# Hash bits of two attention heads: the small second terms stacked in the rows for one matmul, and the first pair's preparation rearranged

### Which function is being tuned?

```python
# q, k, v: (2, 8, 768, 64); proj: (64, 6)
q_bits = (np.einsum('bhsd,dk->bhsk', q, proj) > 0)
k_bits = (np.einsum('bhsd,dk->bhsk', k, proj) > 0)
q_bucket = np.sum(q_bits * powers, axis=-1)
k_bucket = np.sum(k_bits * powers, axis=-1)
mask = q_bucket[:, :, :, None] == k_bucket[:, :, None, :]
scores = scale * np.matmul(q, k.transpose(0, 1, 3, 2))
scores = np.where(mask, scores, -1e9)
attn = np.exp(scores - np.max(scores, axis=-1, keepdims=True))
attn = attn / (np.sum(attn, axis=-1, keepdims=True) + 1e-09)
x = np.matmul(attn, v)             # 1536 tokens x 512 after the heads are laid side by side
g = mish(x @ w_in); x = g @ w_out  # w_in 512 x 2048
...                                # 8 experts, 512 x 1024 each, weights P from 8 balancing rounds
out += P[:, e:e + 1] * (np.maximum(x @ w1[e], 0.0) @ w2[e])
```

### What was edited?

For pairs 1 to 7, SyncE copies the rests of q of both heads into one tile `t_q` (head 0 in rows 0 to 63, head 1 in rows 64 to 127), and the rests' counterparts for k into `t_k`. GpSimd makes two stacked weights, `pq_both` and `pk_both`, once. A chunk of bits is then three matmuls: one for each head and one for both heads' remaining terms. The copies of k wait for the bits of the pair before, and the first load of the mish weights, whose tile now shares its place with `t_q` and `t_k`, waits for the last bits.

In pair 0 the bits stay at four matmuls a chunk. There q is loaded in 64 rows only, `p_raw` and `consts` are loaded from ScalarE's queue, ScalarE rounds the projection instead of GpSimd, six of TensorE's 26 filling transposes come after the bits of q, five are added after those of k, and the first scores wait for the first of the two k masks only.

```diff
--- before.py
+++ after.py
@@ -72,6 +72,11 @@
     q_raw = nc.alloc_sbuf_tensor_at("q_raw", [P, 2, S], F32, offset=shared.w_hi_at)
     k_raw = nc.alloc_sbuf_tensor_at("k_raw", [P, 2, S], F32, offset=shared.w_hi_at + 8 * S)
 
+
+    t_q = nc.alloc_sbuf_tensor_at("t_q", [P, 2, S], F32R, offset=shared.w_lo_at)
+    t_k = nc.alloc_sbuf_tensor_at("t_k", [P, S], F32R, offset=shared.w_lo_at + 8 * S)
+    pq_both = nc.alloc_sbuf_tensor_at("pq_both", [P, P], F32R, offset=shared.w_lo_at + 12 * S)
+    pk_both = nc.alloc_sbuf_tensor_at("pk_both", [P, P], F32R, offset=shared.w_lo_at + 12 * S + 4 * P)
     w_raw = nc.alloc_sbuf_tensor_at("w_raw", [P, 4, 2 * NC], F32, offset=shared.w_lo_at)
 
     shared.heads_at = nc.sbuf_base
...
@@ -164,10 +173,9 @@
             sp.dma_start(v_sb[:, h % 4, :, :].rearrange("p t d -> p (t d)"), v_p[h, :, :])\
               .then_inc(v_loaded[(h // 2) % 2], 16)
 
-        sp.dma_start(q_raw[:, 0, :], q_t[0, :, :]).then_inc(first_loaded[0], 16)
-        sp.dma_start(q_raw[:, 1, :], q_t[1, :, :]).then_inc(first_loaded[1], 16)
-        sp.dma_start(p_raw[:, :, :], proj_rows).then_inc(consts_loaded, 16)
-        sp.dma_start(consts[:, :], mask_consts).then_inc(consts_loaded, 16)
+
+        sp.dma_start(q_raw[0:D, 0, :], q_t[0, 0:D, :]).then_inc(first_loaded[0], 16)
+        sp.dma_start(q_raw[0:D, 1, :], q_t[1, 0:D, :]).then_inc(first_loaded[1], 16)
         sp.dma_start(k_raw[:, 0, :], k_t[0, :, :]).then_inc(first_loaded[2], 16)
         sp.dma_start(k_raw[:, 1, :], k_t[1, :, :]).then_inc(first_loaded[3], 16)
 
@@ -182,8 +190,15 @@
 
             sp.wait_ge(head_parts, 4 * h + 1)
             sp.dma_start(as_f32(q_mask[0:D, h % 4, :]), as_f32(q_st[0:D, h % 4, :])).then_inc(q_copied[h % 4], 16)
+            half = slice(h % 2 * D, h % 2 * D + D)
+            sp.dma_start(as_f32(t_q[half, h // 2 % 2, :]), as_f32(q_st[0:D, h % 4, :]))\
+              .then_inc(t_q_copied[h // 2 % 2], 16)
+            sp.wait_ge(head_parts, 4 * h + 4)
+            if h >= 4 and h % 2 == 0:
+
+                sp.wait_ge(items_ready, bits_item(h // 2 - 1, 1) + 1)
+            sp.dma_start(as_f32(t_k[half, :]), as_f32(k_mask[0:D, h % 4, :])).then_inc(t_k_copied, 16)
             if h + 2 < BH:
-                sp.wait_ge(head_parts, 4 * h + 4)
                 load_qk(h + 2, [heads_loaded[h % 2]] * 2)
             if h % 2 == 1 and h >= 5:
 
@@ -196,6 +211,8 @@
                 sp.dma_start(as_f32(k_mask[D:P, h % 4, :]), as_f32(k_mask[D:P, h % 4 - 1, :])).then_inc(k_copied, 16)
 
         sp.wait_ge(head_parts, 4 * BH)
+
+        sp.wait_ge(items_ready, bits_item(PAIRS - 1, 1) + 1)
         for u in range(4):
             sp.dma_start(w_raw[:, u, :], slices[u, :, :]).then_inc(first_slices[u], 16)
 
@@ -207,16 +224,13 @@
         pool.wait_ge(proj_ready, 2)
         pool.affine_select(out=ident[:, :], in_=ident[:, :], compare_op=ALU.not_equal, fill=1.0,
                            base=0, pattern=[[-1, P]], channel_multiplier=1).then_inc(proj_ready, 1)
-        pool.wait_ge(consts_loaded, 32)
-        round_high(pool, pq_hi[:, :, :], p_raw[:, :, :], one[:, :]).then_inc(proj_ready, 1)
-        round_high(pool, pk_st[:, :, :], p_raw[:, :, :], one[:, :]).then_inc(proj_ready, 1)
-        pool.wait_ge(proj_ready, 5)
+        pool.wait_ge(proj_highs, 1)
         pool.tensor_tensor(pq_lo[:, :, :], p_raw[:, :, :], as_f32(pq_hi[:, :, :]), ALU.subtract)\
             .then_inc(proj_ready, 1)
-        pool.wait_ge(proj_ready, 6)
+        pool.wait_ge(proj_highs, 2)
+        pool.wait_ge(proj_ready, 4)
         pool.tensor_tensor(pk_st[D:P, :, :], p_raw[D:P, :, :], as_f32(pk_st[D:P, :, :]), ALU.subtract)\
             .then_inc(proj_ready, 1)
-        round_high(pool, pk_top[0:D, :, :], p_raw[0:D, :, :], one[0:D, :]).then_inc(proj_ready, 1)
 
         def split(h):
             slot, raw = h % 4, h % 2
@@ -240,7 +254,16 @@
             pool.tensor_tensor(x_slice(x_lo, pair), o_norm[:, :], as_f32(x_slice(x_hi, pair)),
                                ALU.subtract).then_inc(x_lo_ready, 1)
 
-        pool.wait_ge(proj_ready, 8)
+        pool.wait_ge(proj_ready, 5)
+        pool.wait_ge(proj_highs, 3)
+
+        for i, (dst, src) in enumerate(((pq_both, pq_lo), (pk_both, pq_hi))):
+            for j in range(2):
+                rows = slice(j * D, j * D + D)
+                if i + j:
+                    pool.wait_ge(both_made, 2 * i + j)
+                round_high(pool, dst[rows, :], as_f32(src[rows, j, :]), one[rows, :]).then_inc(both_made, 1)
+        pool.wait_ge(both_made, 4)
         for pair in range(1, PAIRS):
             if pair >= 3:
                 x_low(pair - 3)
@@ -266,11 +289,13 @@
                 if h >= 2:
                     pe.wait_ge(q_copied[h % 4], 16 * ((h - 2) // 4 + 1))
                 pe.wait_ge(q_masked, h + 1)
-                if pair == 0:
+                if pair >= 1 and side == 1:
+                    pe.wait_ge(k_copied, 16 * pair)
+                if m == 0:
+
                     pe.wait_ge(k_masked, 1)
-                elif side == 1:
-                    pe.wait_ge(k_copied, 16 * pair)
-                pe.wait_ge(items_used, bits_item(pair, 1) + 1)
+                else:
+                    pe.wait_ge(items_used, bits_item(pair, 1) + 1)
             pe.wait_ge(items_used, item - 1)
             q_cols = slice(t * P, (t + 1) * P)
             for c in range(2):
@@ -287,6 +312,11 @@
                 pe.wait_ge(first_lows, 2 + 2 * side)
             else:
                 pe.wait_ge(head_parts, 4 * (2 * pair + 1) + 4)
+                pe.wait_ge(both_made, 4)
+                if side == 0:
+                    pe.wait_ge(t_q_copied[pair % 2], 32 * ((pair + 1) // 2))
+                else:
+                    pe.wait_ge(t_k_copied, 32 * pair)
             if item >= 2:
                 pe.wait_ge(items_used, item - 1)
             for c in range(2):
@@ -294,12 +324,18 @@
                 parts = []
                 for j in range(2):
                     slot = (2 * pair + j) % 4
-                    if side == 0:
+                    if pair >= 1:
+                        parts += [(pq_hi[:, j, :], q_st[:, slot, cols]) if side == 0 else
+                                  (pk_st[:, j, :], k_hi[:, slot, cols])]
+                    elif side == 0:
                         parts += [(pq_hi[:, j, :], q_st[:, slot, cols]), (pq_lo[:, j, :], q_st[:, slot, cols])]
                     else:
                         parts += [(pk_st[:, j, :], k_hi[:, slot, cols]), (pk_top[:, j, :], k_mask[:, slot, cols])]
+                if pair >= 1:
+                    parts += [(pq_both[:, :], t_q[:, pair % 2, cols]) if side == 0 else (pk_both[:, :], t_k[:, cols])]
                 for i, (w, x) in enumerate(parts):
-                    last = pe.matmul(score_ps[item % 2][:, c, 0:HS], w, x, start=(i == 0), stop=(i == 3))
+                    last = pe.matmul(score_ps[item % 2][:, c, 0:HS], w, x, start=(i == 0),
+                                     stop=(i == len(parts) - 1))
             last.then_inc(items_ready, 1)
 
         def turn(n):
@@ -356,13 +392,19 @@
                 bits(pair + 1, 1)
 
         pe.wait_ge(proj_ready, 3)
-        for _ in range(26):
+
+        for _ in range(20):
             pe.transpose(turn_ps[0][:, 0:P], ident[:, :], ident[:, :])
-        pe.wait_ge(proj_ready, 7)
+        pe.wait_ge(proj_ready, 4)
         bits(0, 0)
-        pe.wait_ge(proj_ready, 8)
+        for _ in range(6):
+            pe.transpose(turn_ps[0][:, 0:P], ident[:, :], ident[:, :])
+        pe.wait_ge(proj_ready, 5)
+        pe.wait_ge(proj_highs, 3)
         pe.wait_ge(cleared, 2)
         bits(0, 1)
+        for _ in range(5):
+            pe.transpose(turn_ps[0][:, 0:P], ident[:, :], ident[:, :])
         scores(0)
         scores(1)
         for n in range(STEPS):
@@ -465,7 +507,7 @@
         dve.memset(shared.ones[:, :], 1.0).then_inc(shared.ones_ready, 1)
         for h in range(2):
             dve.wait_ge(first_highs, h + 1)
-            dve.tensor_tensor(q_st[D:P, h, :], q_raw[D:P, h, :], as_f32(q_st[D:P, h, :]), ALU.subtract)\
+            dve.tensor_tensor(q_st[D:P, h, :], q_raw[0:D, h, :], as_f32(q_st[0:D, h, :]), ALU.subtract)\
                .then_inc(first_lows, 1)
         for h in range(2):
             dve.wait_ge(first_highs, h + 3)
@@ -557,11 +599,19 @@
                 query_mask(pair + 1)
 
 
+        act.dma_start(p_raw[:, :, :], proj_rows).then_inc(consts_loaded, 16)
+        act.dma_start(consts[:, :], mask_consts).then_inc(consts_loaded, 16)
         act.preload_act_table_set("natural_log_exp_and_others")
-        for i, (dst, src) in enumerate(((q_st, q_raw), (k_hi, k_raw))):
+        for i, (dst, src, rows) in enumerate(((q_st, q_raw, D), (k_hi, k_raw, P))):
             for h in range(2):
                 act.wait_ge(first_loaded[2 * i + h], 16)
-                act.activation(dst[:, h, :], src[:, h, :], ACT.Copy).then_inc(first_highs, 1)
```

(11 more changed lines are left out.)

### Where does the old version spend its time?

The page is one execution under the profiler, slowest core; times in us unless marked ns, Lnnn a source line. Parts: engine busy times, 40 slices in busy tenths (PEclk is TensorE's granted clock), DMA queues, the critical chain, the costliest instruction groups (busy, mean ns, idle before and its releaser), DMA issues.

```text
span 1516.2 us, 19783 instructions
## 1 busy us (share of the span) xinstructions
PE 1504.1 (99%) x7737; PEld 1301.0 (86%) x7737; DVE 704.9 (46%) x1248; ACT 555.7 (37%) x1031; POOL 561.5 (37%) x419
## 2 busy tenths in 40 slices
PE   7999999999999999999999999999999999999999
PEld 7777777888888888899889998899889998899888
DVE  7677774111122367644444544445444444444444
ACT  6776776444454332234222232222322312223221
POOL 5553554444443434324043151431523315224040
PEclk9999999999999999999999999999999999999999
DMA  4232222322321201011010110101101101011011
GB/s 160 79 99 96 79 77 90 119 97 95 96 95 50 66 7 56 1 56 49 8 56 1 56 57 0 56 8 49 56 1 56 33 24 56 1 56 49 8 37 62
DMA packets 36061, 83.21 MB, mean 55 GB/s; under 512 B 4288, under 2 KB 6464, under 8 KB 35968
## 3 DMA queue, kind: packets, MB, share of 16 engines
q1 hardware_dynamic: 35968, 81.94, 16.8%
HBM read 74.65 MB, written 3.15 MB: 51 GB/s over the span
## 4 chain that ended last, share of the span: by engine, by line
PE 98%; DVE 1%; POOL 0%; DMA 0%; ACT 0%; issue 0%; SPq 0%; ACTq 0%
PE ps L1011 12%; PE ps L1012 12%; PE ps L1010 11%; PE wide_ps L942 10%; PE wide_ps L944 10%; PE wide_ps L943 10%; PE ps L312 5%; PE ps L327 5%; PE wide_ps L599 3%; PE ps L652 3%; PE wide_ps L598 3%; PE ps L651 3%; PE wide_ps L600 3%; PE ps L653 3%; PE wide_ps L279 2%; PE wide_ps L280 2%
## 5 line engine op out<-in xcount | busy, mean ns | idle before, releaser
L1012 PE MATMUL ps<-w_lo,ge_hi 128*128 128x512 f32 x768 | 300.2, 391 | 0.0
L1011 PE MATMUL ps<-w_hi,ge_lo 128*128 128x512 f32 x768 | 300.0, 391 | 0.0
L1010 PE MATMUL ps<-w_hi,ge_hi 128*128 128x512 f32 x768 | 299.5, 390 | 0.0
L889 POOL TENSOR_TENSOR w_lo<-stage_a,w_hi 128x512 fp32r<-128x512 f32 x64 | 63.6, 1014 | 513.7 <-ACT w_hi L1099 513.7
L1282 DVE SCALAR_TENSOR_TENSOR out_sb<-ps,route,out_sb 128x512 f32<-128x512 f32 x168 | 126.1, 751 | 228.4 <-PE ps L1012 228.4
L1139 ACT ACTIVATE ge_hi<-c 128x384 fp32r<-128x384 f32 x192 | 96.9, 525 | 296.6 <-DVE c L1244 166.9
L1012 PEld LDWEIGHTS ps<-w_lo,ge_hi 128*128 128x128 f32 x768 | 144.1, 188 | 30.3
L1011 PEld LDWEIGHTS ps<-w_hi,ge_lo 128*128 128x128 f32 x768 | 144.2, 188 | 28.6
L1010 PEld LDWEIGHTS ps<-w_hi,ge_hi 128*128 128x128 f32 x768 | 144.3, 188 | 28.3
L942 PE MATMUL wide_ps<-xa_hi,w_hi 128*128 128x384 f32 x448 | 150.6, 336 | 1.0 <-DVE u L1227 0.5
L944 PE MATMUL wide_ps<-xa_hi,w_lo 128*128 128x384 f32 x448 | 150.1, 335 | 0.0
(11 more groups left out here) (162 smaller groups left out, 2988.0 us busy)
## 6 DMA issues: line engine op xcount, KB each, us to landing
staged<-slices SPq DMA_DIRECT2D x44, 512.0 KB, 3.6
stage_a<-slices SPq DMA_DIRECT2D x32, 512.0 KB, 5.2
stage_b<-slices SPq DMA_DIRECT2D x64, 256.0 KB, 2.8
q_raw<-q_t SPq DMA_DIRECT2D x16, 384.0 KB, 3.1
k_raw<-k_t SPq DMA_DIRECT2D x16, 384.0 KB, 4.6
v_sb<-v_p SPq DMA_DIRECT2D x16, 192.0 KB, 2.6
out<-out_sb SPq DMA_DIRECT2D x12, 256.0 KB, 2.0
q_mask<-q_st SPq DMA_DIRECT2D x14, 192.0 KB, 3.7
```

The costliest lines, as they stand in the source:

```text
L1010: pe.matmul(bank, ge_hi[:, f, rows], w2_hi[:, f, :], start=(f == 0), stop=False)
L1011: pe.matmul(bank, ge_lo[:, f, rows], w2_hi[:, f, :], start=False, stop=False)
L1012: last = pe.matmul(bank, ge_hi[:, f, rows], w2_lo[:, f, :], start=False, stop=(f == 3))
```

### How fast was the old version?

| | us |
|---|---|
| Time, median of 3 | 1517.63 |
| The profiled execution's own time | 1517.95 |
| Its span in the profile | 1516.2 |
| TensorE busy | 1504.1 (99%) |
| VectorE / ScalarE / GpSimd busy | 704.9 / 555.7 / 561.5 |
| First step's scores (L279) begin | 17.89 |
| TensorE's share of the chain that ended last | 98% |

### What was expected?

The prediction took TensorE to bound the kernel where the change acts: 1517.6 us, less 4.9 for fewer matmuls and 1.5 for the earlier start, gives 1511.2 us, range 1508.8 to 1513.6.

### Did it help?

The kernel needs nearly the same time, 0.18% less.

The change takes 1515.43 us as the median of 22 runs (1512.68 to 1516.82); the kernel before, on the same chips, 1517.78 us (22 runs, 1516.8 to 1519.12). The ratio is 0.9982, 95% interval 0.9976 to 0.9988. The kernel is 0.18% faster by that ratio, 2.7 us; the medians differ by 2.4 us. Forecast were 6.4 us. The profiled execution of the change took 1514.72 us and that of before 1517.95, so the two traces differ by 3.2 us; that difference is accounted for here.

A forecast was written before the change was run, and what follows sets the result against it.

The forecast's parts named there:

- The direction: Whole kernel: faster by over 0.2% with a chance of 0.93, within 0.2% with 0.05, slower with 0.02.
- the first term: Bits of pairs 1 to 7: 28 fewer matmuls at 0.174 us save 4.9 us, all on TensorE's own chain.
- 7 us to spare in 26: From 44 to 70 us: TensorE is busy throughout, while VectorE, ScalarE and GpSimd have 7 us or more to spare.
- the start's term: Start, pair 0: bits and scores begin about 3 us earlier, of which about 1.5 us stay after pair 1's first bits.
- The step that the bits of pair 1 would be held by GpSimd's split: First bits of pair 1: TensorE waits, as GpSimd's split of heads 2 and 3 ended only 1 us ahead before.
- The loads' date: Loads of heads 2 and 3: only about 0.7 us earlier, since they wait for the first pair's splits.
- room in the later pairs: Later pairs: GpSimd ends its split some 6 us ahead of the bits, enough for a copy landing after about 3.7 us.
- The rival, a late copy of k in every pair: Every pair: TensorE waits 0.8 us or more, 7 times; with no start gain about 1518.5 us; no separate chance given.

### Why was the prediction wrong?

Forecast were 1511.2 us, 1508.8 to 1513.6; measured were 1515.43, 1.8 us above the range. The main cause: TensorE ran into a wait of 3.47 us at the bits of pair 1 and then ran at a granted clock of 0.50, which cost 1.6 us, so that in the traces the faster start lost 0.7 us where 1.5 were to be gained. That is 2.2 us of the 3.2 missing in the traces. The other 1.0 was lost behind ScalarE.

- **The direction and the first term's mechanism held.** TensorE bounds the kernel where the change acts, and 28 matmuls at about 0.174 us make 4.9 us; six matmuls now stand in 1.15 us where eight took 1.49. With the new start taken out and only the bits by 12 matmuls, the kernel took 1514.44 us against 1518.38 before, 3.9 us less.

- **That term was sized by TensorE's rows alone, and it is 3.9 us and not 4.9.** The forecast said that all of the 4.9 us lies on TensorE's own chain, and that VectorE, ScalarE and GpSimd have 7 us to spare in 26. Over a pair they have; in one step they have not. Behind the bits of k, ScalarE spreads the reciprocal sums to a wide tile and does an exponential, the rounding of a finished pair (0.83 us) and two masks (1.76 us for both) without a gap before it copies the next turn. Before, that chain was just hidden. Now TensorE comes 0.34 us sooner and waits 0.16 to 0.18 us for it in each of six pairs. With the rounding moved two steps later, the period of the later pairs fell from 28.77 to 28.61 us.

- **The failed step is the start's term: of 3 us gained ahead of pair 1, 1.5 were to stay. In the change's trace 0.9 stay and the low clock takes 1.6, a loss of 0.7.** The step that the bits of pair 1 would be held by GpSimd's split was right, and even the order of its size: they start 0.9 us earlier, where 1.5 was said. Two things were missed in it. First, the scores begin 4.6 us earlier and not 3. The bits of pair 0 begin 2.3 us earlier (7.83 against 10.14 us), TensorE idles 1.75 us ahead of them and not 3.49, and they run at a granted clock of 1.00, about 0.18 us each; before, it was 0.50 and 0.32 us. What is gained ahead of a fixed appointment is only a longer wait. Second, the wait has a price of its own, which the forecast put at nothing: TensorE idles 3.47 us, and from 1.5 us behind that until about 34 us the granted clock stands at 0.50, for 1.6 us. The Trainium skill, "TensorE: Matmul & The Clock Gate", section "HAM oscillation — how this bites in real kernels", tells of the same sequence, a wait for a transfer behind which the next matmuls run at the low clock. The trace agrees in kind, with 2.83 us for eight products that take 1.51 at full clock, though here the first eight matmuls behind the wait still ran at the full one.

- **What shows it.** With 30 idle transposes in the place of the wait the kernel took 1514.03 us, 1.4 less than the change's median of 1515.43, and the bits of k followed those of q after 3.98 us instead of 5.61. With q and k of head 2 loaded early, so that GpSimd starts at 11.06 us instead of 14.83, the bits of pair 1 start 3.3 us sooner, the clock stays at 1.00 there, and the kernel took 1510.01 us, ratio 0.9945 to the kernel before. The start's gain was real, and loads that waited for their buffers held it back.

- **Part of the miss is chance and the meeting of the two halves.** The new start with the old bits took 1516.31 us against 1518.38, 2.1 us less: by itself it gained about what was forecast, and in its trace TensorE idled 2.93 us at the same place without a low clock behind it. With the stacked bits the wait is 0.5 us longer, as a copy into `t_q` must land too. In the change 20 of 22 runs had a mean granted clock below 1.000, with the start alone 6 of 11. Alone the halves brought 3.9 and 2.1 us, together 2.7; 0.6 us of that difference has no cause shown.

- **The loads' date was about right.** The forecast said that heads 2 and 3 would land about 0.7 us earlier; in the change's trace GpSimd began 0.4 us earlier (14.83 against 15.27), and 0.8 and 1.1 in two other traces with the same early start (14.46 with the wait filled, 14.20 with the old bits). It left out for pair 1 that a copy into `t_q` now stands between the split and the bits: issued at 24.12 us, it landed 4.7 us later, just behind the split's end at 28.55. The forecast gave such a copy room in the later pairs, and there it has it, as GpSimd ends some 6 us ahead.

- **The rival, a late copy of k in every pair, did not come.** These copies land 2.5 to 2.7 us after their issue, and no bits of k wait for one. Seven waits of 0.8 us with 4.9 us saved would have made 1518.3 us, a little less than the 1518.5 given for it.

- **What stays open.** The change's median lies 0.7 us above its profiled run, and its runs spread over 4.1 us, those of the kernel with the early loads over 0.7. The two fastest runs of the change (1512.68 and 1513.21 us) are the only ones with a mean granted clock of 1.000, and of the three slowest two (1516.02 and 1516.82) have 0.996. That fits a low stretch that differs in length from run to run, but only one of these runs has a trace, and the two lie 2.5 us below the median, more than the 1.6 us of the traced stretch. Why the clock fell behind some waits and not behind others is not shown. The same page of the Trainium skill, section "What's actually happening", says that one kernel runs a different number of cold matmuls at its start from run to run; the clocks listed here agree with it in kind.

### What carries over to other kernels?

Before a start is made faster, look for the first wait that it will run into: here pair 1's split, which ended 1 us ahead of TensorE, bounded everything ahead of it, and letting it begin 3.8 us earlier brought 5.4 us more, against 2.7 for the whole change. Count an idle stretch of TensorE with what follows it, the matmuls at the low clock. And read the slack of the other engines in the step where work is taken away, not over a stage.

### What did the runs show of the hardware?

- Idle stretches of TensorE and the granted clock behind them, one trace each. With the new start and the old bits, 2.93 us ahead of the first bits of pair 1 left the clock at 1.00. In the change 3.47 us in the same place were followed, 1.5 us after TensorE had resumed, by about 3.4 us at 0.50; with that stretch filled by transposes the clock stayed at 1.00.
- Shorter ones can be followed by it too. With the old start and the stacked bits, 2.25 us ahead of the first scores, with a low clock still shortly before, were followed by a mean of 0.71 from 20 to 25 us; in the kernel before 2.26 us in the same place left it at 1.00. With the early loads and ScalarE's rounding moved, 1.93 us ahead of the first bits were followed by matmuls 0.32 us apart from 8.2 us on; in the change 1.75 us there were not.
- In these traces a matmul of 384 columns follows the one before after about 0.174 us at a granted clock of 1.00 and after 0.32 us at 0.50.
- GpSimd took 1.83 us for a subtraction over 64 x 768 elements for which VectorE took 1.18 (two in 2.35, in the first pair of the kernel before), 1.6 times as long. The Trainium skill, "GPSIMD Engine Reference", section "3.1 Elementwise — side-by-side cycle accounting", has 1.96 times for an addition with 2048 elements. With 768 the measured ratio here is smaller. It is GpSimd's four passes, 6.9 us a head, that set the date of pair 1.
